# Attention and two expert layers in fp32: the guard of the softmax sums on ScalarE, the transfers of the reciprocals split in the queue

## The diff under test

ScalarE adds the constant to the sums, between the high copies of a head's fourth and fifth tile, where VectorE did it ahead of the low part of the fourth tile. The wait that protects the guarded sums from being overwritten, free before by VectorE's order, becomes a wait for the reciprocals of the head before. In SyncE's queue the two transfers of the reciprocals are taken apart: the first stays where it was, and the second (with its wait for the first) is issued in the next head, behind that head's one-hot rows.

```diff
--- before.py
+++ after.py
@@ -317,10 +317,13 @@
                 sp.dma_start(raw_v[s][:, :, :].rearrange("p t d -> p (t d)"), v_heads[2 * i + s, :, :])\
                     .then_inc(v_loaded[s], 16)
 
-            def spread_reciprocals(m, i, s, first):
+            def store_reciprocals(m):
 
                 sp.wait_ge(rec_done, m + 1)
                 sp.dma_start(sum_rec_tiles[m, :, :], row_rec[:, :]).then_inc(rec_stored, 16)
+
+            def spread_reciprocals(m, i, s, first):
+
                 sp.wait_ge(rec_stored, 16 * (m + 1))
                 if s == 0 and not first:
                     sp.wait_ge(x_scaled, 2 * i)
@@ -418,11 +421,13 @@
                 for s in range(2):
                     if s or not first:
                         move_onehots(2 * i + s + 1, 1 - s)
+                    if s or not first:
+                        spread_reciprocals(2 * i + s - 1, i + (s - 1) // 2, 1 - s, first)
                     load_v(i + 1, s, False)
                     move_k(2 * i + 2 + s, s)
                     if not last:
                         load_qk(i + 2, s, False)
-                    spread_reciprocals(2 * i + s, i, s, first)
+                    store_reciprocals(2 * i + s)
                     move_q(2 * i + 2 + s, i + 1, s)
 
             for s in range(2):
@@ -436,6 +441,7 @@
                 attention(i, False, False)
             attention(PAIRS - 2, False, True)
             move_onehots(HEADS - 1, 1)
+            spread_reciprocals(HEADS - 3, PAIRS - 2, 1, False)
 
 
             sp.wait_ge(stacks_moved[1], 48 * PAIRS)
@@ -443,9 +449,11 @@
             sp.wait_ge(qk_split, HEADS)
             load_gate(0)
             load_gate(1)
+            store_reciprocals(HEADS - 2)
             spread_reciprocals(HEADS - 2, PAIRS - 1, 0, False)
             sp.wait_ge(score_mm, TILES * HEADS)
             load_gate(2)
+            store_reciprocals(HEADS - 1)
             spread_reciprocals(HEADS - 1, PAIRS - 1, 1, False)
 
             def store(t, tiles):
@@ -712,6 +720,12 @@
                                      bias=neg_max[:, slot:slot + 1],
                                      accum_out=row_sum[s][:, t:t + 1]).then_inc(exp_done, 1)
 
+            def guard_sums(m, s, first):
+                act.wait_ge(exp_done, 6 * m + TILES)
+                if not first:
+                    act.wait_ge(rec_done, m)
+                nc.scalar.activation(guarded[:, :], row_sum[s][:, :], ACT.Copy, bias=EPS).then_inc(sums_guarded, 1)
+
             def pT_high(g, t):
                 half, tt = t // HT, t % HT
                 act.wait_ge(pT_mm, g + 1)
@@ -759,6 +773,7 @@
                     if first and s == 0:
                         wp_high(FK - 1)
                     pT_high(6 * m + 3, 3)
+                    guard_sums(m, s, first and s == 0)
                     pT_high(6 * m + 4, 4)
                     exp(1, 0)
                     pT_high(6 * m + 5, 5)
@@ -992,10 +1007,6 @@
                                         -SCALE, None, ALU.mult, ALU.min,
                                         accum_out=neg_max[:, slot:slot + 1]).then_inc(score_scaled, 1)
 
-            def guard_sums(m, s):
-                dve.wait_ge(exp_done, 6 * m + TILES)
-                nc.vector.tensor_scalar(guarded[:, :], row_sum[s][:, :], EPS, None, ALU.add).then_inc(sums_guarded, 1)
-
             def reciprocals(m, first):
                 dve.wait_ge(sums_guarded, m + 1)
                 if not first:
@@ -1054,7 +1065,6 @@
                     add_parts(-1, 1)
                     if first and s == 0:
                         wp_low(FK - 1)
-                    guard_sums(m, s)
                     pT_low(6 * m + 3, 3)
                     scale(1, 1)
                     reciprocals(m, first and s == 0)
```

## What the kernel has to compute

```python
# q, k, v: (2, 8, 768, 64), fp32; 16 heads
mask = q_bucket[:, :, :, None] == k_bucket[:, :, None, :]      # hash of sign bits of q @ proj, k @ proj
scores = scale * np.matmul(q, k.transpose(0, 1, 3, 2))
scores = np.where(mask, scores, -1000000000.0)
scores = scores - np.max(scores, axis=-1, keepdims=True)
attn = np.exp(scores)
attn = attn / (np.sum(attn, axis=-1, keepdims=True) + 1e-09)   # the sum plus 1e-09 is "guarded"
x = np.matmul(attn, v)                                         # then (1536, 512)
...
x = ((x @ w1) * (x @ w2)) @ w3 @ w_out
for e in range(4):
    out += p[:, e:e + 1] * (np.maximum(x @ w1_e[e], 0.0) @ w2_e[e])
```

## The kernel as it stood

| | |
|---|---|
| time, median of 3 runs (lowest to highest) | 996.9 us (995.01 to 997.57) |
| time of the profiled execution, its span | 995.64 us, 993.8 us |
| PE busy | 978.9 us (99%) |
| DVE busy | 633.6 us (64%) |
| ACT busy | 451.8 us (45%) |
| POOL busy | 403.5 us (41%) |
| granted TensorE clock | full in all 40 slices |

### Profiler output for the unedited kernel

One profiled execution on the slowest core, in us unless ns is written; L12 is line 12 of the kernel. 1 busy time (PEld: TensorE's weight loads), 2 busy tenths in 40 slices (PEclk: granted clock), 3 DMA queues, 4 the chain that ended last, 5 costly groups with the idle time before them and its releaser, 6 DMA issues.

```text
span 993.8 us, 15662 instructions
## 1 busy us (share of the span) xinstructions
PE 978.9 (99%) x5398; PEld 905.3 (91%) x5398; DVE 633.6 (64%) x964; ACT 451.8 (45%) x821; POOL 403.5 (41%) x380
## 2 busy tenths in 40 slices
PE   8999999999999999999999999999999999999998
PEld 6889898999989999999998998989989899898997
DVE  5359999999997996598755353453534535355342
ACT  4257777878775543455552240422404224042230
POOL 2102424246596992695163160431604316043130
PEclk9999999999999999999999999999999999999999
DMA  7435555555443220111010110101101011010102
GB/s 245 125 76 134 131 133 121 131 130 134 103 106 94 65 65 22 36 29 44 30 35 22 45 42 22 43 22 43 43 28 35 21 42 42 27 37 21 42 21 106
DMA packets 81965, 66.87 MB, mean 67 GB/s; under 512 B 32896, under 2 KB 67840, under 8 KB 81920
## 3 DMA queue, kind: packets, MB, share of 16 engines
q1 hardware_dynamic: 81920, 66.29, 24.2%
HBM read 44.20 MB, written 3.19 MB: 48 GB/s over the span
## 4 chain that ended last, share of the span: by engine, by line
PE 63%; POOL 1%; issue 0%; ACT 0%; DVE 0%; POOLq 0%; ACTq 0%
PE ps L295 21%; PE ps L296 21%; PE ps L297 21%; POOL w_raw L578 0%; POOL c L646 0%; POOL w_raw L582 0%; POOL a L631 0%; ACT w_hi L730 0%; POOL c L631 0%; POOL v_sum L625 0%; ACT kept L807 0%; POOL w_raw L585 0%; DVE acc L1283 0%; POOLq L484 0%; POOL w_raw L579 0%
## 5 line engine op out<-in xcount | busy, mean ns | idle before, releaser
L625 POOL TENSOR_TENSOR v_sum<-kept,kept 128x384 f32<-128x384 f32 x48 | 51.8, 1079 | 287.7 <-ACT kept L807 287.7
L1283 DVE SCALAR_TENSOR_TENSOR acc<-ps,gate,acc 128x512 f32<-128x512 f32 x96 | 72.0, 750 | 140.0 <-PE ps L297 140.0
L807 ACT COPY kept<-ps 128x384 f32<-128x384 f32 x144 | 67.7, 479 | 204.1 <-PE ps L297 203.1
L297 PE MATMUL ps<-v_hi,hid_lo 128*128 128x512 f32 x384 | 149.6, 390 | 0.0
L296 PE MATMUL ps<-v_lo,hid_hi 128*128 128x512 f32 x384 | 149.5, 389 | 0.0
L295 PE MATMUL ps<-v_hi,hid_hi 128*128 128x512 f32 x384 | 149.4, 389 | 0.0
L991 DVE TENSOR_SCALAR_CACHE_REDUCE expo<-ps 128x768 f32<-128x768 f32 x96 | 91.7, 955 | 14.6 <-PE ps L1394 11.1
L711 ACT ACTIVATE expo<-expo,neg_max 128x768 f32<-128x768 f32 x96 | 90.5, 942 | 8.4 <-DVE expo L991 6.9
L719 ACT CAST pT_hi<-ps 128x768 fp32r<-128x768 f32 x96 | 75.2, 801 | 36.5 <-PE ps L1405 36.0
L1009 DVE TENSOR_TENSOR pT_lo<-ps,pT_hi 128x768 fp32r<-128x768 f32 x96 | 90.3, 945 | 1.2 <-ACT pT_hi L719 1.2
L1132 DVE TENSOR_TENSOR u_sum<-ps,kept 128x384 f32<-128x384 f32 x48 | 26.6, 555 | 100.4 <-PE ps L297 100.4
(11 more groups left out here) (158 smaller groups left out, 2530.8 us busy)
## 6 DMA issues: line engine op xcount, KB each, us to landing
w_raw<-in_moe_w SPq DMA_DIRECT2D x64, 128.0 KB, 2.5
e_raw<-in_moe_w SPq DMA_DIRECT2D x64, 128.0 KB, 2.3
v_raw<-in_moe_w SPq DMA_DIRECT2D x32, 256.0 KB, 3.4
w_raw<-in_moe_w SPq DMA_DIRECT2D x8, 512.0 KB, 4.2
raw_qk<-in_q SPq DMA_DIRECT2D x16, 192.0 KB, 3.0
raw_qk<-in_k SPq DMA_DIRECT2D x16, 192.0 KB, 3.5
raw_v<-in_v SPq DMA_DIRECT2D x16, 192.0 KB, 2.8
k_main<-q_main SPq DMA_DIRECT2D x16, 192.0 KB, 2.5
```

Of the source, the lines that this page charges most:

```text
L297: return nc.tensor.matmul(out_ps, lhs_lo, rhs_hi, start=False, stop=stop, skip_group_check=onto)
L625: nc.gpsimd.tensor_tensor(v_sum[:, :], kept[s][1][:, :], kept[s][2][:, :], ALU.add).then_inc(v_done, 1)
L807: nc.scalar.copy(kept[s][n][:, :], ps[4 * s + n][:, 0:HALF]).then_inc(kept_done, 1)
L1283: nc.vector.scalar_tensor_tensor(acc[:, t, :], ps[4 * ((h + t // 4) % 2) + t % 4], gate_f[:, bass.ds(t * E + e, 1)], acc[:, t, :], ALU.mul ...
```

## Measured

New time over old: 0.9896, so faster.

The changed kernel takes 986.6 us (median of 4 runs, 985.92 to 987.60) against 997.24 us for the kernel before in the same comparison: the ratio is 0.9896, with a 95% interval of 0.988 to 0.9912. It is 10.6 us, or 1.0%, faster.

The account below looks back on a forecast made before the run. The prediction took TensorE to bound attention, its pT_lo waits being recoverable: 16 heads times 0.45 to 0.75 us is 7 to 12 us, taken as 8.5 us; 996.9 less 8.5 gives 988.4 us, range 983.5 to 994.0.

Parts of the forecast that it names:

- TensorE's waits for that low part: Attention, transposes of the exponentials: waits for pT_lo from VectorE, 7.1 us in 13, or 11.7 us seen from weight loads.
- The sum, 16 heads times 0.45 to 0.75 us: Attention: gain of 7 to 12 us, taken as 8.5 us because some returns as waits for ScalarE or scaled scores.
- the guard ended 0.03 us after GpSimd's subtraction: VectorE ahead of the fourth tile's pT_lo: guard of median 947 ns read as held by GpSimd's traffic.
- TensorE could use only what it had waited: Fourth tile's pT_lo starts about 0.9 us sooner; TensorE gains only 0.45 to 0.75 us a head.
- ScalarE's share: One added instruction a head ahead of the fifth pT_hi, estimated 0.2 us, expected to fit into ScalarE's idle time.
- The strongest case for a slower kernel: ScalarE's addition between two copies costs 0.5 us a head, 0.3 us net: about 1002 us; chance of over 0.3% slower 0.04.
- The split of the transfers: SyncE's queue freed earlier for the next head's q rows; given nothing, since TensorE hardly waits for transfers there.

## Afterwards

### Why the prediction was right

**The forecast.** It said 988.4 us, within 983.5 to 994.0, with 86 chances in 100 for a kernel faster by over 0.3%; measured were 986.6 us and a ratio of 0.9896 (0.988 to 0.9912). The main cause of the 10.6 us: one tiny addition, the guard of the softmax sums on 128x6 values, stood 0.95 us a head on VectorE because it was held until a GpSimd instruction had ended, ahead of the low part of the transposed scores that TensorE needs next. With the addition on ScalarE alone and the transfers as they were, the kernel took 989.1 us against 997.2 us.

**What bounds attention.** The prediction took TensorE's waits for that low part, 7.1 us by the matmuls and 11.7 us by the weight loads, as what could be won. Right: after the change 0.3 us of the first is left, the 11.7 us are gone, and the gated layer's first product starts 8.3 us earlier in the profile (291.93 in place of 300.26 us; 290.57 in a second profile of the changed kernel). Everything behind it takes as long as before, 500.8 us for the experts in both. The sum, 16 heads times 0.45 to 0.75 us, was 7 to 12 us, of which the prediction took 8.5 us because some would come back as other waits. The profiles show 8.3 us of span, the medians 10.6 us. Nothing is seen to come back: the weight loads' waits for VectorE's scaled scores fell too, from 3.6 to 2.2 us, and so the full sum was nearer to the medians than the reduced one.

**Why the addition took so long.** The prediction read it from one head, in which the guard ended 0.03 us after GpSimd's subtraction. Right, and it holds in all sixteen heads of the kernel before: read instruction by instruction, the guard ends 0.03 to 0.04 us behind a GpSimd instruction in each (in one head that is the first of two multiplications that run back to back, which a merged row hides). Two experiments made it a cause. The same addition in the form that also writes an accumulator, in the same place on VectorE, took 0.14 us in the midst of the subtraction. And in its old form late in the head it took 0.16 us where GpSimd was idle and as long as GpSimd's instruction still ran, up to 1.67 us, in the nine heads where it was busy. The Trainium skill ("SBUF — State Buffer", Who interferes with whom) says that a tensor_scalar between tiles of SBUF can enter a mode that takes a port pair shared with GpSimd, that whoever comes second blocks until the other is done, and that the form that also writes out its accumulator is not among those that can enter it. The traces agree with what that rule makes of the times: the guard waits for GpSimd's instruction, to its end, and the form with the accumulator doesn't. That it is a port which they share, no run here shows.

**What of its 0.95 us counted.** The prediction held that TensorE could use only what it had waited, about half. Right: 0.89 us of unheld work, put into the same place of the changed kernel, moved the end of attention by 6.2 us (7.6 us against the changed kernel's second profile), not by 16 times 0.89 or 14.2 us; a further 1.65 us a head then cost 29.9 us, its full length of 26 us and more, at a granted clock of 0.97. VectorE has some 0.4 to 0.5 us of slack a head there and no more.

**ScalarE's share.** The prediction gave it 0.2 us a head, hidden in idle time. Right: it takes 207 to 235 ns, the kernel without any guard takes 987.5 us, the same as the changed one, and three additions a head in place of one took 987.0 us against 987.6 us. The strongest case for a slower kernel, a wait moved to ScalarE's copy, did not come about: VectorE does wait 4.2 us in ten for ScalarE's high copies, but it waits 4.6 us in twelve without any addition on ScalarE, and TensorE doesn't notice either.

**The split of the transfers.** The prediction gave it nothing. By itself that is right, 997.0 us against 997.15 us. But it is not the whole of it: with the guard in the unheld form on VectorE and the transfers left together, TensorE waited 2.3 us in five for one-hot rows that stood in the queue behind the second transfer, and the kernel took 991.6 us; with the transfers split as well, it waited 0.2 us and took 987.5 us, 2.6 us of that gained in attention. The two parts needn't be a sum: a queue can become a limit once the head is shorter. How much the split gives with the guard on ScalarE stays open: 989.1 us without it and 986.6 to 987.6 us with it, but TensorE's matmuls waited only 0.2 us for one-hot rows without it, attention ended almost equally early (291.5 us against 291.9 and 290.6 us), and the difference lay in the gated stage, for a reason that is open.

### What to carry to other kernels

When a very small operation has a long row with a wide spread, look at where it ends and not at how long it is: if its end is always another engine's end, suspect a hold, and try another form or another engine rather than fewer elements. Both worked here. Price such an operation by what the engine that bounds the stage waits for behind it, which here was a little over half of its length. After a stage gets shorter, look at what it passed by: a blocking wait in a queue that had cost nothing before may be the next limit.

### What the runs showed that was not expected

- Two unused tiles of 32 bytes per partition, which put all tiles allocated later 64 bytes further on, made the changed kernel 0.4% faster (983.28 against 987.56 us on the same chip) with not one instruction changed. It shows in the spacing of the 384-column matmuls of the late stages that read a moved tile; those that read only tiles which hadn't moved kept theirs. A single such tile of 32 bytes showed none of it in the one run that had it (501.1 us for the experts, against 500.8 us with no tile moved and 498.5 us with 64 bytes). Why the place matters is open; it is a reminder that a difference of 0.4% between kernels whose tiles don't lie alike may have nothing to do with the edit. The kernels before and after the change have the same tiles in the same places.
- The reciprocal on VectorE is slow by element: 0.18 us for 6 values per partition, 0.84 to 0.90 us for 120, so about 6 ns a value, where a subtraction of 768 values takes 0.95 us.
- With 2.54 us a head of additional work on VectorE, TensorE was busy 44 to 46 us of each 50 us in attention, and its granted clock was 0.97 in most of that stage; with 0.89 us it was busy 48 to 49 us at 1.00.
